# Gate and v loads behind the first q and k, and the zeros of expert 0's rows moved to the load queue

**Trace summary.** The page is one execution under the profiler, slowest core; times in us unless marked ns, Lnnn a source line. Parts: engine busy times, 40 slices in busy tenths (PEclk is TensorE's granted clock), DMA queues, the critical chain, the costliest instruction groups (busy, mean ns, idle before and its releaser), DMA issues.

```text
span 1389.0 us, 25584 instructions
## 1 busy us (share of the span) xinstructions
PE 1352.9 (97%) x9544; PEld 1205.8 (87%) x9545; DVE 584.4 (42%) x1113; ACT 446.4 (32%) x818; POOL 163.1 (12%) x264
## 2 busy tenths in 40 slices
PE   6999899999999999999999999999999999999996
PEld 5999899999999999988888888888888888888885
DVE  4777656254435343443423324333243333433332
ACT  2677444243334232332212213122132221222221
POOL 1444300000000000065100101001010010100101
PEclk9999899999999999999999999999999999999998
DMA  8898657154436333320200101001010010100000
GB/s 276 276 330 295 224 205 235 55 192 143 163 119 214 121 122 112 129 69 1 62 1 0 60 0 60 0 0 60 0 60 0 0 60 0 60 0 0 30 0 30
DMA packets 45621, 130.75 MB, mean 94 GB/s; under 512 B 6672, under 2 KB 14352, under 8 KB 45584
## 3 DMA queue, kind: packets, MB, share of 16 engines
q1 hardware_dynamic: 17760, 60.86, 12.9%
q0 software_dynamic: 14720, 48.28, 10.0%
q10 hardware_dynamic: 13104, 21.16, 4.5%
HBM read 91.69 MB, written 38.32 MB: 94 GB/s over the span
## 4 chain that ended last, share of the span: by engine, by line
PE 95%; issue 1%; DVE 1%; ACT 1%; DMA 1%; ACTq 0%; POOL 0%; SPq 0%; DVEq 0%; POOLq 0%
PE psum L1202 29%; PE psum L1204 28%; PE psum L1203 28%; PE psum L1136 2%; PE psum L1106 1%; PE psum L1087 1%; PE psum L1212 1%; PE psum L1098 1%; PE psum L1120 1%; ACT wa_hi L498 0%; DMA stage<-in_w_stream 0%; DMA qk<-in_qk_t 0%; PE psum L1149 0%; POOL out L486 0%; DVE wa_lo L741 0%
## 5 line engine op out<-in xcount | busy, mean ns | idle before, releaser
L704 ACT ACTIVATE elu<-psum 128x512 f32<-128x512 f32 x144 | 86.1, 598 | 551.5 <-PE psum L1204 551.5
L987 DVE TENSOR_SCALAR elu<-elu 128x512 f32<-128x512 f32 x144 | 62.1, 431 | 468.8 <-ACT elu L704 468.8
L1202 PE MATMUL psum<-wa_hi,h_hi 128*128 128x512 f32 x576 | 225.1, 391 | 0.0
L1203 PE MATMUL psum<-wa_lo,h_hi 128*128 128x512 f32 x576 | 224.2, 389 | 0.0
L1204 PE MATMUL psum<-wa_hi,h_lo 128*128 128x512 f32 x576 | 224.2, 389 | 0.0
L1203 PE MATMUL psum<-xs_lo,wb_hi 128*128 128x512 f32 x576 | 224.1, 389 | 0.0
L1204 PE MATMUL psum<-xs_hi,wb_lo 128*128 128x512 f32 x576 | 224.1, 389 | 0.0
L1202 PE MATMUL psum<-xs_hi,wb_hi 128*128 128x512 f32 x576 | 224.1, 389 | 0.0
L1202 PE MATMUL psum<-h_hi,wa_hi 128*128 128x272 f32 (+2 forms) x480 | 150.2, 313 | 5.2 <-ACT ranks L514 2.9
L1202 PE MATMUL psum<-xs_hi,wa_hi 128*128 128x272 f32 (+2 forms) x480 | 149.2, 311 | 0.4 <-DVE xs_lo L840 0.4
L1204 PE MATMUL psum<-xs_hi,wa_lo 128*128 128x272 f32 (+2 forms) x480 | 148.8, 310 | 0.0
(11 more groups left out here) (186 smaller groups left out, 1881.2 us busy)
## 6 DMA issues: line engine op xcount, KB each, us to landing
stage<-in_w_stream SPq DMA_DIRECT2D x80, 512.0 KB, 3.5
qk<-in_qk_t SPq DMA_DIRECT2D x36, 512.0 KB, 5.9
x_in<-rows_dram POOLq DMA_DIRECT2D x15, 768.0 KB, 5.9
y_dram<-y_out ACTq DMA_DIRECT2D x14, 768.0 KB, 5.6
v_in<-in_v ACTq DMA_DIRECT2D x36, 260.0 KB, 5.3
x_in<-y_dram POOLq DMA_DIRECT2D x8, 1024.0 KB, 5.6
rows_dram<-zeros POOLq DMA_DIRECT2D x8, 768.0 KB, 5.0
rows_dram<-zeros POOLq DMA_DIRECT2D x1, 1536.0 KB, 10.3
```

The lines of the kernel that those rows point to most:

```text
L704: act.activation(elu_e[f % 2], mid[f % 4][:, :], ACT.Exp).then_inc(e_made, 1)
L987: dve.tensor_scalar(elu_e[f % 2], elu_e[f % 2], 1.0, -1.0, ALU.min, ALU.add).then_inc(t_made, 1)
L1202: pe.matmul(dst, a[0], b[0], start=first, stop=False)
L1203: pe.matmul(dst, a[0], b[1], start=False, stop=False)
```

**Starting point.**

| what | value |
|---|---|
| median of three runs | 1393.04 us |
| profiled execution: its own time, span | 1390.43 us, 1389.0 us |
| TensorE busy over the span | 1352.9 us (97%) |
| chain that ended last, TensorE's share | 95% |
| DMA busy share, 40 to 80 us and 80 to 120 us | 0.89, 0.97 |
| DMA busy share, 35 to 40 us | 0.62 |

**Reference program.**

```python
# q, k, v: (8, 8, 576, 64), chunks of 64 tokens
scores = (q_c @ k_c.transpose(0, 1, 2, 4, 3)) / sqrt(64)
attn = exp(scores - scores.max(-1, keepdims=True))
x = (attn / attn.sum(-1, keepdims=True)) @ v_c        # -> (4608, 512), one row per token

e_idx = argmax(x @ w_gate, axis=1)                    # 8 experts, F = 1024
gate_w = softmax(x @ w_gate)[arange(N), e_idx]
eom = sigmoid(x @ w_output_gate)
for e in range(8):
    mask = e_idx == e
    y[mask] = gate_w[mask, None] * eom[mask, e, None] * (relu(x[mask] @ w1[e]) @ w2[e])

h = y @ w_in                                          # (512, 2048)
out = where(h > 0, h, exp(min(h, 0)) - 1) @ w_out     # (4608, 512)
```

**Change tried.** The two gate loads are issued behind the q and k loads of the first four tiles instead of ahead of them. ScalarE waits for the first q and k before it issues the first v loads. The zeros of expert 0's rows are written by the load queue behind tile 13's q and k load, and not by GpSimd after the third tile's scores; they have a semaphore of their own, so GpSimd's count of the later fills is 16 lower throughout.

```diff
--- before.py
+++ after.py
@@ -80,6 +80,7 @@
     EARLY_ROWS = ROWS
     EARLY_AT = TILES + 3
     ZEROED = 6 * P
+    ZEROED_AT = 13
     assert WIDE <= ROWS and NARROW + ROWS <= ZEROED
     V1 = D + 1
     LOADS, XR, SCATTERS = 4, 12, 4
@@ -226,7 +227,7 @@
         piece_loaded = [sem(f"piece_loaded{i}") for i in range(STAGES)]
         piece_hi, piece_split = sem("piece_hi"), sem("piece_split")
 
-        fills, fills_passed, blocks_passed = sem("fills"), sem("fills_passed"), sem("blocks_passed")
+        prefilled, fills, fills_passed, blocks_passed = sem("prefilled"), sem("fills"), sem("fills_passed"), sem("blocks_passed")
         rows_loaded, mid_made, hi_made, mid_split = sem("rows_loaded"), sem("mid_made"), sem("hi_made"), sem("mid_split")
         h_used, y_act, y_dve, y_stored = sem("h_used"), sem("y_act"), sem("y_dve"), sem("y_stored")
 
@@ -275,8 +276,9 @@
                 wait(sp, piece_split, split)
                 sp.dma_start(stage[i][:, :], w_stream[bass.ds(n, 1), :, :].rearrange("a p c -> (a p) c")).then_inc(piece_loaded[i], 16)
 
-            for a, w in enumerate((w_gate, w_output_gate)):
-                sp.dma_start(gates[:, :, a * E:(a + 1) * E], w.rearrange("(k p) e -> p k e", p=P)).then_inc(gates_loaded, 16)
+            def load_gates():
+                for a, w in enumerate((w_gate, w_output_gate)):
+                    sp.dma_start(gates[:, :, a * E:(a + 1) * E], w.rearrange("(k p) e -> p k e", p=P)).then_inc(gates_loaded, 16)
 
             def load_tile(n):
                 s = n % LOADS
@@ -285,6 +287,12 @@
 
             for n in range(TILES):
                 load_tile(n)
+                if n == LOADS - 1:
+                    load_gates()
+                if n == ZEROED_AT:
+                    sp.wait_ge(consts_made, 4)
+                    sp.dma_start(rows_dram[0:ZEROED, :].rearrange("(t p) d -> p t d", p=P),
+                                 zeros[:, :].unsqueeze(1).to_broadcast([P, ZEROED // P, DM])).then_inc(prefilled, 16)
                 if n >= TILES - STAGES:
                     load_piece(n - (TILES - STAGES), n - (TILES - STAGES), 0)
 
@@ -369,9 +377,6 @@
                                         in_=x_tok[n % XR][:, :, :, :].rearrange("p r h d -> p (r h d)"), in_offset=None).then_inc(scattered[n % SCATTERS], 16)
 
             pool.wait_ge(consts_made, 4)
-            pool.wait_ge(scores_made, 3)
-            pool.dma_start(rows_dram[0:ZEROED, :].rearrange("(t p) d -> p t d", p=P),
-                           zeros[:, :].unsqueeze(1).to_broadcast([P, ZEROED // P, DM])).then_inc(fills, 16)
             for it in range(ITERS):
                 g = group_after(it, 5)
                 if g is not None and g < ON_POOL:
@@ -389,7 +394,7 @@
                         half = (t1 - t0) // 2
                         for n in range(t0 + half * (lag - 7), t0 + half * (lag - 6)):
                             if n == 0:
-                                pool.wait_ge(fills, 16)
+                                pool.wait_ge(prefilled, 16)
                             if n == EARLY_TILES:
                                 pool.wait_ge(rows_loaded, 16)
                             scatter(n)
@@ -415,7 +420,7 @@
 
                 with pool.If(extra_blocks > 0):
                     with pool.Fori(0, extra_blocks) as i:
-                        load_rows(first + i + 1, e * BUCKET + position(pool, e, i + 1), e * 16 + 32)
+                        load_rows(first + i + 1, e * BUCKET + position(pool, e, i + 1), e * 16 + 16)
                 pool.engine_nop()
 
             pool.wait_ge(head_made, 1)
@@ -433,11 +438,11 @@
                 first, extra_blocks = expert_table(pool, expert_row(e), (FIRST_BLOCK, EXTRA))
                 following = pool.snap(e + 1)
                 tokens = expert_table(pool, expert_row(following), (COUNT,))[0]
-                pool.wait_ge(fills, pool.snap(e * 16 + 32))
+                pool.wait_ge(fills, pool.snap(e * 16 + 16))
                 pool.sem_inc(fills_passed, 1)
                 fill_behind(following, tokens)
                 later_rows(e, first, extra_blocks)
-                load_rows(first + extra_blocks + 1, following * BUCKET, e * 16 + 48)
+                load_rows(first + extra_blocks + 1, following * BUCKET, e * 16 + 32)
             later_rows(E - 1, *expert_table(pool, table[0:1, E - 1, :], (FIRST_BLOCK, EXTRA)))
 
             last_first, last_extra = expert_table(pool, table[0:1, E - 1, :], (FIRST_BLOCK, EXTRA))
@@ -462,7 +467,7 @@
             x_in_free = pool.snap(all_blocks * (KC + FC) + KC)
             pool.wait_ge(mid_made, x_in_free)
             pool.sem_inc(blocks_passed, 1)
-            pool.wait_ge(fills, 16 * (E + 1))
+            pool.wait_ge(fills, 16 * E)
             pool.wait_ge(blocks_passed, 3)
 
             def load_columns(g):
@@ -502,6 +507,7 @@
                     wait(act, attn_made, n - LOADS + 1)
                     act.dma_start(v_in[n % LOADS][:, :, :, :].rearrange("p r c v -> p (r c v)"), v_1[n]).then_inc(v_loaded[n % LOADS], 16)
 
+            act.wait_ge(qk_loaded[0], 16)
             for n in range(LOADS - 3):
                 load_values(n)
```

**Effect.** New time over old: 0.9975, so close to no change.

The changed kernel takes 1388.8 us (median of 21 runs, 1384.15 to 1395.35), the kernel before 1393.26 us (21 runs, 1391.25 to 1395.71). The ratio is 0.9975, 95% interval 0.9966 to 0.9984: faster by 3.5 us, 2.2 to 4.7 us. The two medians lie 4.5 us apart; where this text gives a gain or a loss, it is that of the ratio, and a difference of medians is named as one. The profiled execution has a span of 1385.8 us where the kernel before had 1389.0.

A forecast was written before the change was run, and what follows sets the result against it. TensorE was taken to set the pace, with steady tiles of about 3.1 us and no semaphore wait. The terms 1.4 + 5.4 - 3 = 3.8 us gave 1389.2 us, within 1385.0 to 1393.8.

The forecast's parts named there:

- 1.4 us at the start: Kernel start: two gate issues, 0.50 us each or nearly so, and shared DMA engines leave first q/k's path; 1.0 to 1.8 us gained.
- 5.4 us for a stop of TensorE in the sixth tile that goes away: Sixth tile: the 3.42 us stop and about 2 us of half clock afterwards both vanish with the fill gone.
- 3 us given back: Fourteenth tile: fill lands about 53.5, first scatter waits some 3.7 us, TensorE about 2 us, plus clock dip or slower loads.
- the move of the zeros: Fill moved behind tile 13's load: 5.4 us gained in the sixth tile, about 3 us given back later.
- the transfer's share: Kernel start: part of the 1.0 to 1.8 us from gate packets and first v tiles no longer sharing DMA engines.
- the clock dip behind it: After the sixth tile's stop: clock granted at 0.50 for some microseconds, costing about 2 us, expected to vanish.
- the arrival of instructions: Sixth tile: the 3.42 us stop without semaphore read as instructions arriving late behind the 1.5 MB fill.
- the clock behind the wait: Fourteenth tile: after TensorE's wait of about 2 us, a short clock dip or slower loads make the loss about 3 us.

**Why the time fell, and what of the forecast was off.**

The forecast was 1389.2 us, from three terms: 1.4 us at the start, 5.4 us for a stop of TensorE in the sixth tile that goes away, and 3 us given back because the zeros land too late at the fourteenth tile. Measured were 1388.8 us, a ratio of 0.9975 or 3.5 us less; the total held by luck, because the errors cancelled. By the profiles the start gave 1.8 us more than forecast, the stop 0.7 us less, and 1.8 us more were given back. By the runs the forecast had the parts the wrong way round: it gave 1.4 us to the start and 2.4 us to the move of the zeros, and alone the start gained 4.7 us and the move 0.7 us (from a gain of 2.6 us to a loss of 1.3 us).

**The main cause is the start.** The gates behind the first q and k and the held-back v loads, alone, made the kernel 4.7 us faster (ratio 0.9966, 0.9955 to 0.9977), at least as much as the whole change (3.5 us, ratio 0.9975). The move of the fill (the zeros of expert 0's rows) alone changed nothing that is clear of the noise (ratio 0.9995, 0.9981 to 1.0009). In the profile the first q and k land earlier by two things: the two gate issues ahead of theirs cost 1.04 us, and the transfer itself took, in the chain of the kernel before,

```profile
2.15 5.49 DMA qk<-in_qk_t
```

and 3.3 to 3.4 us when it had the DMA engines more to itself. It was then issued at 1.11. In a kernel with the same start (the one with two fills at the third tile) it took 3.26 us in the chain, and TensorE's first line in order of time is:

```profile
4.50 1.13 PE L1155 MATMUL psum<-qk 64*64 64x64 f32 x32 [4.50 <-DMA qk<-in_qk_t]
```

The forecast had the mechanism and gave it 1.0 to 1.8 us; in this pair of profiles it was 3.2 us. The mis-sized term is the transfer's share: 2.1 us rather than a few tenths. With the gates alone moved, the first scores started at 5.41 us, with the v loads held back too at 4.5 to 4.6 us, before at 7.78 us. One caution: a kernel with the old start showed 6.64 us in its profile, so the gain is 2.0 to 3.2 us by the profiles. The runs give 4.7 us, with 3.2 as the lower bound; where the rest would lie, no profile shows.

**The stop in the sixth tile became shorter and did not vanish.** The forecast said it would vanish with the clock dip behind it. TensorE stops in the middle of a group of matmuls, in seven of eight kernels after the ninth matmul of the group, with no semaphore behind it; in the eighth it stops once, after the twenty-ninth matmul of the same group in the next tile, where two others stop a second time. The profiles, one of each kernel, fall in two sets:

| kernel | fill at the third tile | stop, us | from tile 5's scores to tile 8's, us | beyond 9.7 us and the stop |
|---|---|---|---|---|
| before | yes | 3.42 | 16.0 | 2.9 |
| start edits alone | yes | 3.71 | 19.2 | 5.8 |
| gates alone | yes | 3.36 | 16.5 | 3.4 |
| start edits, fill twice | yes | 3.20 + 0.52 | 19.3 | 5.9 |
| changed kernel | no | 0.97 + 0.43 | 11.3 | 0.2 |
| fill move alone | no | 1.44 | 17.0 | 5.9 |
| changed, fill three tiles earlier | no | 1.79 | 17.2 | 5.7 |
| changed, fill two tiles later | no | 1.25 | 14.1 | 3.1 |

(Tiles 13 to 16 of the kernel before, the same place in the loop and undisturbed, took 9.7 us.) With the fill in the stretch the stop is 3.2 to 3.7 us, without it 1.0 to 1.8 us; so the fill does lengthen it, by about 2 us. That the fill was doubled and the stop stayed at 3.20 us, ending 7 us before the last packets of the fills, shows that it does not wait for the fill's bytes to be through. That it is the arrival of instructions was argued, not shown. For it speak the places: it is at one or both of the same two matmuls in all eight profiles, and only in the first turn of the loop; from 36 to 130 us, with the DMA engines as full (share 0.97 from 80 to 120 us before), no such stop of TensorE is longer than 0.3 us. In the window from 14 to 30 us the queue named "instruction" moved three packets, 0.05 MB, among full engines (two to four in the other kernels' profiles), and no wait of a semaphore stands there. The Trainium skill (Runtime: NRT & Kernel Launch, Instruction fetch mechanics) says that an engine's sequencer fetches its instructions in blocks through a DMA queue of its own and that this is mostly hidden; here, if the stops in the first turn of the tile loop are this fetch, 1.0 to 3.7 us show. The Trainium skill (DMA: Bandwidth & Descriptors, Queues, rings and completion order) also says that a DMA engine takes packets from its queues in turn. By that rule a longer queue beside the fetch costs nothing and one queue more does, and the profiles agree: 3.20 us with the fill twice, 3.71 us with it once, 0.97 to 1.79 us without. They would agree as well if it only counted whether the engines are full (share 1.03 to 1.04 during the stop with the fill, 0.70 to 0.93 without); no run tells the two apart.

**The clock behind the stop is worth more than the stop, and varies.** The last column is what the stretch took beyond the stop itself, nearly all of it at a granted clock of 0.50, the lower of the two levels (1.2 GHz). Three of the four kernels without the fill there still lost 3.1 to 5.9 us, behind stops of only 1.25 to 1.79 us, where those with the fill lost 2.9 to 5.9 us; the profiled execution of the changed kernel stayed at 1.00 and lost 0.2 us. Before the change it was 2.9 us, where the forecast had 2. The changed kernel's runs spread from 1384.15 to 1395.35 us, and their granted clocks over the whole execution go with it: 0.988 to 0.990 in the six above 1391 us, 0.991 to 0.995 in the fifteen others. So the clock is behind much of the spread. As an estimate, 0.004 of 1388 us is 11 us at half clock and costs up to 5.6 us. That the low stretches of the slow runs lie in these tiles is argued, as no profile was taken of one. The Trainium skill (TensorE: Matmul & The Clock Gate, HAM oscillation) describes a pattern, a wait for DMA after which TensorE goes on at the lower clock. The trace agrees at the fourteenth tile, where the wait of 1.92 us for a copy that the fill had held has 0.50 behind it; behind the changed kernel's stops of 0.97 and 0.43 us the clock stayed at 1.00. The forecast's 5.4 us is what the two profiles show within 0.7 us (4.7), but it comes from a stop 2 us shorter and a clock that happened to hold, not from both being gone.

**What is given back at the fourteenth tile was named rightly and sized too small.** The forecast let the zeros land about 3.7 us after the first scatter wanted to start, TensorE wait 2 us for the one-hot copy, and 3 us be lost. The fill landed at 44.27 us, the scatter started 3.2 us late against tile 9's scores, and TensorE waited 1.92 us. The mis-sized term is the clock behind the wait, which was given about 1 us: it was at 0.50 from 51 to 57 us, and tiles 13 to 16 took 14.48 us instead of 9.73, so 2.8 of the 4.75 us lost are the clock's. That the moment of landing does this, and not 1.5 MB more in a full stretch, two runs show. With the fill three tiles earlier the wait was gone, tile 14 followed tile 13 after 3.62 us, and the kernel was 9.5 us faster than before (ratio 0.9932, 0.9905 to 0.9959, four runs) instead of 3.5. With the fill two tiles later the wait was 9.36 us, and the kernel was slower than before (ratio 1.0037, 1.0024 to 1.0051).

**The sum by the runs.** Start alone 4.7 us gained; fill away from the third tile with no wait later, 4.7 us more (ratios 0.9932 and 0.9966, whose intervals touch); fill so late that it holds the scatter, 6.0 us lost (0.9975 and 0.9932). That leaves 3.5 us. The two last terms rest on the four runs with the fill three tiles earlier; by the medians they are 3.3 us gained and 2.7 us lost, so their sizes are rough. Either way the second and third nearly cancel, which is why the fill's move alone shows nothing.

**What stays open.** Why the stop has the length it has, and what decides between executions whether the clock falls behind a stop of 1 to 2 us. Two fills at the third tile may cost some 3 us over one (ratios 0.9989 and 0.9966); the profiles don't show where.

**What to carry to other kernels.**

At a kernel's start the first load that work waits for goes first and alone: here 32 KB of gate weights ahead of a q and k load of 512 KB and two v tiles beside it cost 2.0 to 3.2 us at the first matmul. Work taken out of one full stretch has a deadline elsewhere: read from the trace when its first consumer would start without it, subtract the landing time and a few microseconds, and place it there; here 9.8 us of landing before a scatter that wanted to start 8.5 us after the trigger cost 4.8 us, and three tiles earlier TensorE did not wait. Price a stop of TensorE with the clock behind it: a stop of 1.9 us was 4.8 us.

**What was not expected of the hardware.**

- A stop with no semaphore in the first turn of a loop and in no later one, 3.2 to 3.7 us while a third stream kept the DMA engines busy and 1.0 to 1.8 us without it, and not longer with that stream doubled.
- Behind stops of 1.25 to 1.79 us the granted clock was 0.50 long enough to cost 3.1 to 5.9 us, as much as behind stops of 3.2 to 3.7 us (2.9 to 5.9 us). Behind one of 9.36 us at the fourteenth tile it cost less: tiles 13 to 16 took 21.3 us, 2.2 us more than the 9.7 us of before and the stop.
